# Attention inside the tiles: key and query maxima as two entries, the spread and what follows one place later

## The diff under test

The entry "pre" of the tiles' table becomes two. The key maximum ("kmax") keeps its place and the turning ("A") follows it as before; then comes the query maximum with its subtraction on GpSimd ("qmax") in a place of its own; and "B", "E" and "K", "Q", "C", "D0" and "D1" each come one place later. The starts of the pairs stay eight places apart, so that D0 of a pair now shares its place with kmax of the next, and D1 with A. The attention of batch 0, ahead of the tiles, keeps "pre" and its order.

```diff
-            for at_, kinds_ in enumerate((("pre",), ("A",), ("B",), ("E", "K"), ("Q",), ("C",), (), ("D0",), ("D1",))):
+            for at_, kinds_ in enumerate((("kmax",), ("A",), ("qmax",), ("B",), ("E", "K"), ("Q",), ("C",), (), ("D0",), ("D1",))):
                 place_ = 2 + 8 * p_ + at_
                 ATTENTION.setdefault((place_ // 3, place_ % 3), []).extend((kind_, p_) for kind_ in kinds_)
...
-                if kind == "pre":
+                if kind in ("pre", "qmax"):
                     pool.wait_ge(q_maxed, PAIRS * b + p + 1)
                     pool.tensor_tensor(qv, qv, stat, ALU.subtract).then_inc(q_shifted, 1)
...
-                if kind == "pre":
+                if kind in ("pre", "kmax"):
                     dve.wait_ge(k_loaded[p], 16 * b + 16)
                     dve.tensor_reduce(k_part[:, s, :].rearrange("g (h d) -> g h d", h=2), kb.rearrange("g h j d -> g h d j"),
                                       AX_X, ALU.max).then_inc(k_parted, 1)
+                if kind in ("pre", "qmax"):
                     dve.wait_ge(q_loaded[p], 32 * b + 32)
                     dve.tensor_reduce(q_stat[:, p, :], qv, AX_X, ALU.max).then_inc(q_maxed, 1)
```

## The program it belongs to

```python
# q, k, v: (4, 8, 576, 64) float32
q_s = np.exp(q - q.max(-1, keepdims=True)); q_s /= q_s.sum(-1, keepdims=True) + 1e-9
k_s = np.exp(k - k.max(2, keepdims=True));  k_s /= k_s.sum(2, keepdims=True) + 1e-9
kv = np.einsum('bhsd,bhse->bhde', k_s, v)
x = np.einsum('bhsd,bhde->bhse', q_s, kv)       # to 2304 tokens x 512
gate = 1 / (1 + np.exp(-(x @ w_gate)))          # w_gate, w_val: 512 x 1536
x = (gate * (x @ w_val)) @ w_out                # w_out: 1536 x 512
# the third layer: each token goes to its best of 8 experts (argmax of x @ w_route),
# y = relu(x @ w1[e]) @ w2[e], times the token's softmax weight
```

## The kernel as it stood

| what | value |
|---|---|
| median of three runs | 773.35 us (772.22 to 774.32) |
| profiled execution | 770.29 us, span 768.7 us |
| granted TensorE clock | 0.992 |
| PE busy | 727.6 us (95%) |
| DVE busy | 382.1 us (50%) |
| ACT busy | 292.8 us (38%) |
| POOL busy | 270.2 us (35%) |
| one value product in tile 2 | 213.41 to 215.60 us |
| chain that ended last | PE 87%, DVE 5%, DMA 2%, issue 2%, ACT 2% |

### One profiled run, no edit

One profiled execution on the slowest core, in us unless ns is written; L12 is line 12 of the kernel. 1 busy time (PEld: TensorE's weight loads), 2 busy tenths in 40 slices (PEclk: granted clock), 3 DMA queues, 4 the chain that ended last, 5 costly groups with the idle time before them and its releaser, 6 DMA issues.

```text
span 768.7 us, 11439 instructions
## 1 busy us (share of the span) xinstructions
PE 727.6 (95%) x4292; PEld 656.8 (85%) x4292; DVE 382.1 (50%) x849; ACT 292.8 (38%) x507; POOL 270.2 (35%) x240
## 2 busy tenths in 40 slices
PE   1889999999989999999999999999997999999996
PEld 1689999999889988898899989998986998998984
DVE  8745433543377645676444437723862342442532
ACT  2656643113344433543521132432543333433432
POOL 4567641221343332343322232153463442241202
PEclk9999999999999999999999999999999999999998
DMA  9982299900112111121010002222105543351331
GB/s 206 277 277 52 50 121 138 242 6 1 42 40 54 47 35 53 47 47 32 5 38 1 1 1 96 99 52 78 42 1 142 201 107 107 130 169 62 110 123 48
DMA packets 87989, 64.94 MB, mean 84 GB/s; under 512 B 47364, under 2 KB 77576, under 8 KB 87816
## 3 DMA queue, kind: packets, MB, share of 16 engines
q1 hardware_dynamic: 83592, 54.85, 30.2%
q0 software_dynamic: 4352, 9.49, 4.0%
HBM read 49.32 MB, written 15.00 MB: 84 GB/s over the span
## 4 chain that ended last, share of the span: by engine, by line
PE 87%; DVE 5%; DMA 2%; issue 2%; ACT 2%; POOL 1%; SPq 0%; POOLq 0%; DVEq 0%; ACTq 0%
PE val_ps L1083 9%; PE val_ps L1085 9%; PE val_ps L1084 9%; PE gate_ps L1083 8%; PE gate_ps L1085 8%; PE gate_ps L1084 8%; PE acc_ps L1154 7%; PE acc_ps L1156 6%; PE acc_ps L1155 6%; PE acc_ps L1252 3%; PE acc_ps L1251 3%; PE acc_ps L1253 3%; PE attn_ps L1112 1%; DVE k_part L832 1%; PE misc_ps L1130 1%
## 5 line engine op out<-in xcount | busy, mean ns | idle before, releaser
L553 POOL TENSOR_TENSOR h_lo<-h_act,h_hi 128x384 fp32r<-128x384 f32 x72 | 84.7, 1177 | 272.9 <-ACT h_hi L713 272.9
L964 DVE TENSOR_TENSOR h_act<-val_ps,h_act 128x384 f32<-128x384 f32 x72 | 40.0, 556 | 183.6 <-PE val_ps L1085 183.5
L713 ACT ACTIVATE h_hi<-h_act 128x384 fp32r<-128x384 f32 x72 | 37.8, 525 | 241.8 <-DVE h_act L964 241.8
L897 DVE SCALAR_TENSOR_TENSOR product_buf<-row_buf,wr_all 128x512 bf16<-128x512 f32 x144 | 120.8, 882 | 0.6 <-ACT row_buf L685 0.5
L1083 PE MATMUL val_ps<-x_hi,wv_hi 128*128 128x384 f32 x288 | 99.4, 345 | 0.0
L1083 PE MATMUL gate_ps<-x_hi,wg_hi 128*128 128x384 f32 x288 | 98.3, 341 | 0.0
L1085 PE MATMUL val_ps<-x_hi,wv_lo 128*128 128x384 f32 x288 | 97.3, 338 | 0.0
L1084 PE MATMUL val_ps<-x_lo,wv_hi 128*128 128x384 f32 x288 | 96.9, 337 | 0.0
L1085 PE MATMUL gate_ps<-x_hi,wg_lo 128*128 128x384 f32 x288 | 96.8, 336 | 0.0
L1084 PE MATMUL gate_ps<-x_lo,wg_hi 128*128 128x384 f32 x288 | 96.6, 335 | 0.0
L1154 PE MATMUL acc_ps<-wo_hi,h_hi 128*128 128x512 f32 x216 | 89.3, 414 | 0.0
(11 more groups left out here) (187 smaller groups left out, 1493.8 us busy)
## 6 DMA issues: line engine op xcount, KB each, us to landing
w_raw<-in_moe_w SPq DMA_DIRECT2D x36, 512.0 KB, 6.5
k_buf<-in_k SPq DMA_DIRECT2D x16, 288.0 KB, 3.2
q_buf<-in_q SPq DMA_DIRECT2D x32, 144.0 KB, 3.8
v_buf<-in_v SPq DMA_DIRECT2D x32, 144.0 KB, 3.9
moe_rows<-row_buf SPq DMA_DIRECT2D x18, 256.0 KB, 2.2
out_rows<-zeros SPq DMA_DIRECT2D x1, 4608.0 KB, 23.5
wg_raw<-in_moe_w_gate SPq DMA_DIRECT2D x6, 512.0 KB, 8.0
wv_raw<-in_moe_w_val SPq DMA_DIRECT2D x6, 512.0 KB, 7.2
```

The costliest lines, as they stand in the source:

```text
L553: pool.tensor_tensor(h_lo[:, s, :], h_act[:, s, :], h_hi[:, s, :].bitcast(F32), ALU.subtract).then_inc(h_lo_set, 1)
L713: act.activation(h_hi[:, s, :], h_act[:, s, :], ACT.Copy).then_inc(h_hi_set, 1)
L897: dve.scalar_tensor_tensor(out=product_buf[:, x % 2, :], in0=row_buf[:, g, :], scalar=1.0, in1=wr_all[:, e, :], op0=ALU.mult, op1=ALU.mult ...
L964: dve.tensor_tensor(h_act[:, s, :], val_ps[:, 0:T], h_act[:, s, :], ALU.mult).then_inc(gated, 1)
```

## Measured

The edit saved 0.82% of the run time.

The changed kernel took 764.7 us (median of seven, 763.65 to 769.73), the kernel before 772.62 us (seven, 770.45 to 774.32). The ratio is 0.9918, interval 0.9902 to 0.9933, or 6.3 us (5.2 to 7.6) of 772.62. The two medians by themselves lie 7.9 us apart; the ratio on record, with its interval, is the measure used here, and a repeat of both kernels gave 0.9904 (0.9885 to 0.9922), or 7.4 us. The profiled execution has a span of 763.1 us.

What follows compares the result with a forecast made beforehand. TensorE, busy 95% of the span, was taken as the bound, with only its waits in the three attention tiles to win: 6.6 + 0.5 - 0.7 = 6.4 us, so 773.35 - 6.4 = 767.0 us, range 764.6 to 770.6.

Steps and rivals of the forecast that it cites:

- All waits for k_max would go, since a product would stand between turning and spread: TensorE in the attention tiles: a 2.1 us product exceeds the longest wait of 1.9 us, so nearly all 6.6 us go.
- The wait of tile 0 was counted as 1.9 us, and nothing behind it: TensorE at the spread: the longest wait for k_max, 1.9 us, counted within the 6.6 us in five places.
- Half a microsecond of the 1.0 us wait for the key exponential would go: TensorE waiting for an exponential of the keys: about half a microsecond of 1.0 us was to go.
- New waits of 0.7 us, at the second pair, from key loads and exponentials: Tiles: key loads start one place later, the second pair's exponentials stand closer to their use; 0.7 us lost for both.
- Key loads would land in time: Tightest pair: load 3.2 us and reduction 1.55 us, 4.8 us in all, mostly fit before TensorE asks 6.3 us later.
- The forecast's way to about 775 us: Nine loads inside the tiles land late, each stalling TensorE 0.9 us, 8.1 us in all; slower was given 0.04.
- The turning of the last queries behind the last value product costs nothing, and the stages behind only shift: Tile ends: ScalarE and VectorE have the output product to catch up; the expert stages behind only shift; no time counted.

## Looking back

### Why the prediction was right, and which of its steps missed

**The main cause.** In the kernel before, TensorE stopped at five spreads of the key maximum for 6.6 us in all, because VectorE had not yet reduced k_max. In the first pair of each tile the turning and the spread followed one another on TensorE with no product between them, and VectorE did the query maximum (0.93 us) and one other operation first, a routing product in tiles 2 and 3 and the low part of a weight in tile 0; in the last pair of tiles 2 and 3 a product did stand between, but VectorE did the query maximum and the choice of experts before k_max. In the changed kernel these waits are zero, and the three tiles with attention take 7.2 us less. 767.0 us was forecast, 764.7 us measured, inside the range of 764.6 to 770.6, at its lower edge.

**All waits for k_max would go, since a product would stand between turning and spread.** They went; but the reason given is only half of it, and it fails for the last pair, where a product stood between the two before the change and TensorE waited 0.98 us all the same. With the places shifted and the maxima still one entry, the kernel took 766.69 us (ratio 0.9933): TensorE no longer waited for k_max, but the last pair's wait came back as 2 x 0.5 us at the rank sums, since these need the choice of experts, which still stood behind the query maximum. With the entry split and the places kept it took 768.07 us (0.9956): the last pair was freed, and 2.5 us were left in the first pairs. Each half frees what the other does not.

**The wait of tile 0 was counted as 1.9 us, and nothing behind it.** This term was too small: the lower clock behind the wait was left out. After that gap the granted clock fell to 0.50 for part of 46 to 52 us, and two products took 5.7 us in place of 4.1. Tile 0 brought 2.7 us, after 0.8 us of new waits; with the new table in tile 0 alone the gain there was the same 2.7 us, and with only the split, where a wait of 1.17 us was left and the clock stayed at 1.00, it was 2.1 us. All this rests on traces, and on one of the kernel before.

**Half a microsecond of the 1.0 us wait for the key exponential would go.** The wait named is ahead of the tiles and stayed at 1.0 us. What went instead were two waits of 0.5 us of the key-value product in the first pairs of tiles 2 and 3, which the forecast had not listed: about 0.5 us more than the term. The shift took them away: with the shift alone they are gone, with the split alone they grew to 1.8 us.

**New waits of 0.7 us, at the second pair, from key loads and exponentials.** The size was wrong: 3.1 us. At the second pair of tile 0 there are 0.8 us, about the forecast size, but not for key loads: 0.5 for a sigmoid, 0.3 for the queries' normalisation. But 2.3 us are at the last pair of tiles 2 and 3. Before, the two attention exponentials and the routing exponential stood in one place and shared one table load; the shift parted them, and ScalarE took two more loads of 1.28 us in each of the two tiles (511 instructions in place of 507). With the routing exponential moved back beside them these waits went, and the two tiles were 2.3 us shorter in two traces each; in time the gain was 1.3 us with overlapping intervals. The Trainium skill, "ScalarE: Activation LUTs", section "What ACT_TABLE_LOAD costs", gives about 1283 ns for the load, which the trace agrees with, and about 1380 ns of drain beside it, which this trace does not show: the copy ahead of a load ended at 269.02 us, the load ran from 269.03, and the exponential began at 270.32. Here the measured 1.3 us per switch decides.

**Key loads would land in time.** They did: the median was 3.2 us in both kernels, VectorE waited 0.9 us for them in all, and TensorE waited for the key maxima in the tiles as little as before (0.2 us per tile). The forecast's way to about 775 us, nine key loads that each stall TensorE 0.9 us, was not taken; the 0.9 us followed from no row, as the longest landing of 7.4 us and a reduction of 1.55 us, less 6.3 us of products, would be 2.7 us for one load.

**The turning of the last queries behind the last value product costs nothing, and the stages behind only shift.** The first held: the third x product followed at the same distance from the first (3.4 us). The second is open. The stage behind the tiles took 235.1 us before the change and 236.3 and 235.5 us in two traces of the changed kernel; the 1.3 us of the first stand at a gather of 2.03 us, which was 0.98 us in the second. A loss there that comes more often since the change is not excluded.

**The sum.** Forecast: 6.6 + 0.5 - 0.7 = 6.4 us. Shown by the traces: 6.6 of k_max waits, 1.0 of product waits, some 1.5 of clock, less 3.1 of new waits, is 6.0 us; the tiles show 7.2 us. Another 0.5 us in each of tiles 2 and 3 stands in no wait: TensorE's busy time there fell from 86.31 to 85.79 us and from 86.29 to 85.75 us. The timelines show where part of it lies. A product that started right behind attention or routing work took 2.2 us, and an undisturbed one in tile 1 took 2.1 us. In tiles 2 and 3, 21 of the 36 products started so before and 19 in the changed kernel, mainly because the turning of a pair's last queries now shares its place with the turning of the next pair's keys. That makes, by estimate, 0.2 us per tile, and most of the 0.5 us comes with the shift: with the shift alone TensorE was busy 85.9 us in tile 2, with the split alone 86.2 us. The rest was not traced. The close agreement of 6.4 with the measured 6.3 us (ratio 0.9918) is luck in part. Errors stood against each other, a clock loss that was missed and table loads that were missed; and the figure itself is loose, as a repeat of both kernels gave 7.4 us (ratio 0.9904).

### What to carry to other kernels

Where one engine hands a small value to another and needs the answer back, look for a place in its own order where it has a product of its own to do between question and answer, and check what else the answering engine has queued ahead. When a piece of work is moved by one place, ask what it shared its place with: here one place of difference parted exponentials that had shared a table load. Price a gap of TensorE by the stretch behind it as well, since the clock may come back later than the work.

### What the runs showed of the hardware

- In the one trace of the kernel before, a gap of TensorE of 1.88 us within otherwise full work was followed by a granted clock of 0.78, 0.50 and 0.87 in the next three stretches of 2 us; a gap of 1.17 us at the same point in another kernel was followed by 1.00 throughout. Behind the gap of 1.36 us in tile 2 of the kernel before (212 to 218 us) and that of 1.14 us in the changed kernel (274 to 278 us) it was 1.00 too.
- One and the same gather instruction on GpSimd took 0.98 or 2.03 us, the same kernel showing both. In its trace with 2.03 us a subtraction on VectorE had begun 0.06 us ahead of the gather, in that with 0.98 us 0.04 us ahead; in the kernel before (0.99 us) it began 0.11 us behind. No run varies this, so the cause is open.
- In one of two traces of the changed kernel ScalarE waited 7.5 us and VectorE 5.9 us for something that the profile ascribes to no engine and no queue of the core, behind a fill of memory whose issue took 6.4 us there and 3.7 us in the other trace; that tile was 2.8 us longer. The cause is open. A single profile can be off by that much at one point, where the tiles otherwise repeat to 0.05 us.
